# ScalarE instead of GpSimd waits for the last scatter of a fused attention and expert kernel

**Trace summary.** How to read it: one execution, slowest core, us unless ns; L and a number is a source line. 1 busy time by engine, 2 the same in 40 slices (tenths; PEclk the granted TensorE clock), 3 DMA queues, 4 the chain that set the end, 5 groups by cost and what they waited for, 6 DMA issues and landing times.

```text
span 1206.2 us, 19527 instructions
## 1 busy us (share of the span) xinstructions
PE 1161.8 (96%) x6326; PEld 912.9 (76%) x6327; DVE 714.7 (59%) x952; ACT 655.3 (54%) x1147; POOL 514.3 (43%) x378
## 2 busy tenths in 40 slices
PE   5899999999999999999999999999999999999995
PEld 4577777777777777777777778888888888878884
DVE  3887898888987888889775769000505141472300
ACT  2777676676775767767755653333333333333332
POOL 2353234334343343333424246444546464554543
PEclk8999999999999999999999999999999999999998
DMA  8211201212012111120001425111424242462110
GB/s 323 66 68 38 70 1 38 70 38 71 1 38 70 38 37 34 38 70 1 15 21 53 139 96 164 60 40 44 147 79 139 80 136 75 134 218 84 62 44 33
DMA packets 54397, 89.68 MB, mean 74 GB/s; under 512 B 16832, under 2 KB 34882, under 8 KB 53316
## 3 DMA queue, kind: packets, MB, share of 16 engines
q1 hardware_dynamic: 35140, 68.76, 17.7%
q0 software_dynamic: 7568, 20.03, 4.9%
q10 hardware_dynamic: 11632, 0.15, 0.5%
HBM read 70.21 MB, written 20.02 MB: 75 GB/s over the span
## 4 chain that ended last, share of the span: by engine, by line
PE 79%; DVE 10%; ACT 3%; POOL 2%; DMA 2%; issue 2%; SPq 0%; ACTq 0%; DVEq 0%; POOLq 0%
PE ps L1177 74%; DVE u L1032 3%; PE ps L1434 3%; DVE u L1034 1%; DVE u L1029 1%; PE ps L1250 1%; POOL g_lo L581 1%; POOL xx L506 1%; DMA wg<-in_w_gate 1%; ACT u L670 1%; ACT u L667 1%; DVE G L944 1%; PE ps L1197 1%; ACT big L671 1%; DVE r L885 1%
## 5 line engine op out<-in xcount | busy, mean ns | idle before, releaser
L1177 PE MATMUL ps<-W,A 128*128 (+1 forms) x1872 | 447.0, 394 | 1.8 <-ACT A L719 1.3
L1177 PEld LDWEIGHTS ps<-W,A 128*128 128x128 f32 x1872 | 345.5, 188 | 71.7 <-issue 2.8
L581 POOL TENSOR_TENSOR g_lo<-u,g_hi 128x512 fp32r<-128x512 f32 (+1 forms) x144 | 178.1, 1237 | 412.0 <-PE ps L1177 264.9
L1177 PE MATMUL ps<-g_hi,wout 128*128 128x512 f32 x1024 | 337.7, 391 | 0.0
L1177 PEld LDWEIGHTS ps<-g_hi,wout 128*128 128x128 f32 x1024 | 192.2, 188 | 40.9
L1177 PE MATMUL ps<-A,G 128*128 128x512 f32 x768 | 208.4, 407 | 15.3 <-DMA wg<-in_w_gate 8.5
L1032 DVE COPY_PREDICATED u<-big,th 128x512 f32<-128x512 uint8 (+1 forms) x144 | 204.6, 1421 | 21.4 <-DVE u L1029 12.2
L1177 PEld LDWEIGHTS ps<-A,G 128*128 128x128 f32 x768 | 139.4, 191 | 84.5 <-issue 40.5
L1177 PE MATMUL ps<-g_lo,wout 128*128 128x512 f32 x512 | 199.2, 389 | 0.0
L1018 DVE CAST W<-xn 128x1024 fp32r<-128x1024 f32 x28 | 21.5, 767 | 269.6 <-PE ps L1177 269.4
L667 ACT ACTIVATE u<-ps 128x512 f32<-128x512 f32 (+1 forms) x144 | 83.0, 576 | 147.3 <-PE ps L1177 116.2
(11 more groups left out here) (182 smaller groups left out, 1170.5 us busy)
## 6 DMA issues: line engine op xcount, KB each, us to landing
xn<-in_w_experts SPq DMA_DIRECT2D x32, 512.0 KB
xr<-in_x_cols SPq DMA_DIRECT2D x16, 512.0 KB, 4.0
xn<-in_x_rows SPq DMA_DIRECT2D x8, 1024.0 KB, 5.4
x_rows<-xr SPq DMA_DIRECT2D x32, 256.0 KB, 4.2
sp<-in_w_experts SPq DMA_DIRECT2D x16, 512.0 KB
xr<-in_w_experts SPq DMA_DIRECT2D x16, 512.0 KB
win<-in_w_in SPq DMA_DIRECT2D x4, 1024.0 KB, 12.6
Araw<-in_w_out SPq DMA_DIRECT2D x6, 512.0 KB, 4.4
```

Source lines behind the costliest of these rows:

```text
L581: nc.gpsimd.tensor_tensor(g_lo[:, c % GR, 0:n], u[:, c % 2, 0:n], g_hi[:, c % GR, 0:n], ALU.subtract).then_inc(g_lo_made, 1)
L1177: return nc.tensor.matmul(o, l, r, start=start, stop=stop)
```

**Starting point.**

| quantity | value |
| --- | --- |
| median of 3 runs | 1206.68 us (1205.55 to 1207.21) |
| span of the profiled execution | 1206.2 us |
| TensorE (PE) busy | 1161.8 us, 96% |
| VectorE (DVE) busy | 714.7 us, 59% |
| ScalarE (ACT) busy | 655.3 us, 54% |
| GpSimd (POOL) busy | 514.3 us, 43% |

**Computes.**

```python
def _moe2_ref(x, w_gate, w1, w2):            # x: 4608 x 512, 8 experts, F = 1024
    logits = x @ w_gate
    expert_idx = np.argmax(logits, axis=1)
    ...                                       # gate_w: softmax probability of the chosen expert
    for e in range(E):
        mask = expert_idx == e
        xe = x[mask]
        h = np.maximum(xe @ w1[e], 0.0)
        ye = h @ w2[e]
        out[mask] = gate_w[mask, None] * ye
```

**Modification.** After the loops GpSimd now waits for the gathers first and issues the last scatter as its last instruction. ScalarE, behind the scaling of the last tile, waits until all scatters have landed and then increments a new semaphore, which nobody waits for.

```diff
@@ -317,6 +317,7 @@
         scattered = sem("scattered")
+        rows_stored = sem("rows_stored")
@@ -601,9 +602,8 @@  (GpSimd)
             with pool.Fori(MINT, CAPT) as j:
                 with pool.If(j < last + 1):
                     expert_tile(j)
+            pool.wait_ge(gathered, (last + (1 + AHEAD - FIRST)) * 16)
             scatter(last)
-            pool.wait_ge(gathered, (last + (1 + AHEAD - FIRST)) * 16)
-            pool.wait_ge(scattered, (last + 1) * 16)
@@ -847,6 +847,8 @@  (ScalarE)
             load_put(last)
             y_scale(last)
+            act.wait_ge(scattered, (last + 1) * 16)
+            act.sem_inc(rows_stored, 1)
```

**Effect.** The edit hardly moved the run time (-0.19%).

| | before | after |
| --- | --- | --- |
| median of 20 runs | 1207.62 us (1205.55 to 1210.24) | 1205.13 us (1203.16 to 1209.59) |
| span of the profiled execution | 1206.2 us | 1203.0 us |
| last scaling by ScalarE ends | 1195.28 us | 1193.82 us |
| GpSimd's operation for the last scatter starts | 1196.17 us | 1194.72 us |
| from that start to the end | 10.03 us | 8.28 us |

The ratio of the times is 0.9981, with a 95% interval of 0.9972 to 0.9989: 2.3 us less, with 1.3 and 3.4 us as the ends of the interval (the medians in the table lie 2.5 us apart, inside that interval). Of the 3.2 us between the two spans, 1.45 us had arisen before the last scatter started, where the kernels do the same work; 1.75 us lie behind its start, where the change acts, and 1.75 us of 1207.6 us would be a ratio of 0.9986, inside the interval.

What follows compares the result with a forecast made beforehand. The prediction took TensorE to set the time up to the last 12 us. It took 0.1 us before the scatter and 0.6 us behind it from 1206.7 us, giving 1206.0 us, range 1203.8 to 1207.2 us.

Steps and rivals of the forecast that it cites:

- Up to the last scatter nothing is removed or shortened: Before the last 12 us: TensorE sets the time, and the last products, scaling and scatter stay as they were.
- At most 0.16 us is won before the scatter: Before the last scatter on GpSimd: register operations from 1195.94 us move away, at most 0.16 us, estimated 0.1 us.
- The wait for the landing goes under the transfer: Behind the last scatter: GpSimd's own work after its wait goes under the 2.6 us transfer, estimated gain 0.6 us.
- The rest of the 7.4 us: Program end: of about 7.4 us after the landing, all but GpSimd's own part is common to all engines and stays.
- The way to slower: Program end: ScalarE arrives last, GpSimd's closing still waits for its scatter; some 0.4 us added, 1207.1 us; slower, chance 0.03.
- The way to faster by over 0.2%: Program end: over 2.4 of the 7.4 us are GpSimd's own closing; faster by over 0.2%, chance 0.21.

**Why the prediction had the direction right and the size too small.**

The main cause of the 2.3 us (1.3 to 3.4) is that GpSimd no longer holds back its closing DRAIN until its last scatter has landed. That DRAIN, the instruction with which GpSimd closes the program, takes 7.02 us once GpSimd has reached it and finished its last operation. All engines wait for it. Before the change about 1.8 us lay between the scatter's operation and the DRAIN, for the wait for the landing; after it, nothing. Shown by the traces: with the wait on ScalarE and nothing else changed, the time from the start of the last scatter to the end fell from 10.03 to 8.27 us (ratio 0.9987, 0.9977 to 0.9998); with the gather wait moved alone it stayed at 10.0 us (ratio 1.0005, 0.9991 to 1.0019).

- *Up to the last scatter nothing is removed or shortened.* Right. From the start of the last scaling to the start of the scatter 1.58 us passed before and 1.59 us after.
- *At most 0.16 us is won before the scatter by the moved register operations; 0.1 us in the sum.* Missed, small: it is 0.0 us. GpSimd's sequencer ran them between its own instruction for the scatter and the start of the scatter's operation; with one, both or none of them there, the start came 1.58 to 1.59 us behind the start of the scaling. The 0.16 us were misread as well: they count to 1196.10 us, which stands in no row. The first register operation starts at 1195.94 us, the second ends at 1196.05 us, and the scatter's operation starts at 1196.17 us.
- *The wait for the landing goes under the transfer, worth 0.6 us, "ScalarE being quicker to wake and to close".* This is the term that failed in the sum, and no row stood under its 0.6 us. The mechanism, GpSimd's own closing going under the transfer, was right in part (it starts there, and ends long after the landing), but the term was worth 1.75 us in the trace, and ScalarE's speed had no part in it: with 3.8 us of copies added on ScalarE behind its wait the program still ended 8.2 us behind the start of the scatter. Most of the size could have been worked out from rows that the prediction had: the scatter's operation ended at 1197.18 us and the data landed at about 1198.8 us, so 1.6 us of waiting stood between GpSimd and its closing. The closing DRAIN itself, which those rows did not have, began at 1199.0 us. If GpSimd's closing is the last one, all of that is won.
- *The rest of the 7.4 us is an ending common to all engines.* Wrong, and the reason for the small term. 7.02 us are GpSimd's DRAIN alone; before the change the other engines' last DRAINs were done by 1195.3 us, and what all share behind it is about 0.2 us. The prediction's rows did not show what stands there; the trace has it among the instructions of line 83, to which the end of the program is put down.
- *The way to slower: GpSimd's closing still waits for its own scatter to land, nothing is hidden, and 0.4 us are added.* Refuted. With the change in place, a GpSimd subtraction of 1.30 us added behind the scatter, done before the landing, moved the end by 1.23 us; a DRAIN that waited for the landing would have hidden it.
- *The way to faster by over 0.2%: more than 2.4 of the 7.4 us are GpSimd's own.* The condition holds (7.02 us), but the consequence does not follow. What can be won is not the length of the closing but what stood in front of it, about 1.8 us, 0.15% of the time. The measured 0.19% lies within 0.2%, its interval on both sides of that bound.

The forecast of 1206.0 us was 0.7 us under the 1206.68 us of before, a ratio of 0.9994, outside the measured interval of 0.9972 to 0.9989; the measured 1205.13 us lies in the range of 1203.8 to 1207.2 us, which at 3.4 us is wider than the whole effect and so says little for the terms of the sum. Of the measured 2.3 us, 1.75 us are explained by the traces; the other half microsecond is less than the interval's width, and whether it is anything is not settled. Nothing points to an effect ahead of the scatter: the six executions with traces differed by up to 1.9 us in when the last scaling started (1193.05 to 1194.91 us), with no order by whether they had the change.

**What to carry to other kernels.**

At the end of a program look at each engine's closing instruction, which busy shares leave out, and ask which engine closes last and what it waits for before it starts closing. Where one engine closes last, as GpSimd does here, put the wait for a DMA's landing on an engine with slack, and leave nothing between the last operation of the engine with the long closing and that closing. What is won is the wait in front of the closing, not its length, and one more operation on that engine costs nearly its full time (1.23 us for one of 1.30 us). With two halves in a change, time each alone: here one was worth all of the 1.75 us and the other nothing that rows or times show.

**What the runs showed of the hardware.**

GpSimd's closing DRAIN ended 7.02 to 7.03 us after the later of two moments, the end of GpSimd's last operation and its own start, in all six traces. Twice the scatter had landed before it started, and it lasted 7017 ns. Four times it started before the scatter's operation or together with it, and it lasted 8.25, 8.02, 9.52 and 8.25 us, with that operation inside and in the third case the added subtraction too.

Closing DRAINs of other engines that start while the engine's last operation is running end with it. On VectorE the DRAIN of the kernel before lasts 2.06 us, to about 1136.0 us; the engine's last operation ends at 1135.92 us (1133.73 + 2.19). On the weight-load queue of TensorE it lasts 2.14 us, to about 1194.5 us, where TensorE's last products end (1191.76 + 2.71 = 1194.47 us). On ScalarE it lasted 699 ns with the scaling running and 3.68 us with the added copies running; where ScalarE had first waited for the scatter and had nothing left to do, it took 8 ns. On SyncE it took 13 ns. So GpSimd's is the only one that goes on for microseconds after the engine's work is done. The rows of the kernel before, with the last operations of VectorE and TensorE:

```profile
L83 SPq DRAIN  x1: 13/13/13, 1116.5 to 1116.5; - x1
L83 DVEq DRAIN  x1: 2061/2061/2061, 1133.9 to 1133.9; - x1
L83 PEldq DRAIN  x1: 2135/2135/2135, 1192.4 to 1192.4; - x1
```

```profile
1133.73 2.19 DVE L1020 TENSOR_TENSOR W<-xr,W 128x1024 fp32r<-128x1024 f32 x1
1191.76 2.71 PE L1177 MATMUL ps<-W,A 128*128 x10
```

The Trainium skill, page "VectorE: DVE Perf Modes", section "The DRAIN you can't avoid", tells of DRAINs that the runtime puts at the start and end of a program, about 12 ns each on all five engines. The DRAINs of line 83 close the program's own block and need not be the same ones; the 13 ns and 8 ns rows are of that size, the 7017 ns of GpSimd are not. What GpSimd does in these 7.02 us, and whether a program without indirect DMAs would pay them too, was not tried and stays open.
